# Moving the softmax division to GpSimd and keeping the gated product in PSUM

**Profile.** How to read it: one execution, slowest core, us unless ns; L and a number is a source line. 1 busy time by engine, 2 the same in 40 slices (tenths; PEclk the granted TensorE clock), 3 DMA queues, 4 the chain that set the end, 5 groups by cost and what they waited for, 6 DMA issues and landing times.

```text
span 2343.6 us, 34757 instructions
## 1 busy us (share of the span) xinstructions
PE 2287.9 (98%) x13138; PEld 2121.2 (91%) x13138; DVE 1072.9 (46%) x2392; ACT 615.3 (26%) x1348; POOL 434.2 (19%) x287
## 2 busy tenths in 40 slices
PE   5799999999999999999999999999999999999999
PEld 4699999999999899999999999999999999999998
DVE  7888989989765253322222222222222222222222
ACT  5655555555432211111111111111111111111110
POOL 2244344343352101001010010101101010010100
PEclk9799999999999999999999999999999999999999
DMA  4333333333420010001101011010100101011001
GB/s 131 77 90 98 101 101 101 88 108 101 149 82 10 1 37 1 36 1 36 37 1 36 1 37 36 1 37 1 37 22 16 37 1 37 1 36 37 1 28 54
DMA packets 27612, 107.86 MB, mean 46 GB/s; under 512 B 6368, under 2 KB 10464, under 8 KB 22272
## 3 DMA queue, kind: packets, MB, share of 16 engines
q1 hardware_dynamic: 27456, 105.62, 14.3%
HBM read 95.58 MB, written 5.31 MB: 43 GB/s over the span
## 4 chain that ended last, share of the span: by engine, by line
PE 91%; DVE 5%; issue 2%; ACT 1%; DMA 1%; DVEq 0%; POOL 0%; SPq 0%; ACTq 0%
PE psum L980 87%; PE psum L1045 2%; PE psum L1023 1%; DVE probs L772 1%; DVE probs L790 1%; DMA qk_raw<-qk 1%; DVE probs_t_lo L796 1%; DVE x L828 0%; DVE qk_split L803 0%; DVE xl L809 0%; ACT qk_split L653 0%; DVE prob_rec L785 0%; ACT probs L639 0%; DVE gated_hi L851 0%; DVE gated_lo L854 0%
## 5 line engine op out<-in xcount | busy, mean ns | idle before, releaser
L726 ACT ACTIVATE hidden_hi<-psum 128x384 fp32r<-128x384 f32 x384 | 189.0, 492 | 1309.8 <-PE psum L980 1309.7
L980 PE MATMUL psum<-xh,u_hi 128*128 128x384 f32 x1536 | 514.9, 335 | 0.0
L980 PE MATMUL psum<-xh,u_lo 128*128 128x384 f32 x1536 | 514.3, 335 | 0.0
L980 PE MATMUL psum<-xl,u_hi 128*128 128x384 f32 x1536 | 513.7, 334 | 0.0
L922 DVE SCALAR_TENSOR_TENSOR hidden_lo<-psum,hidden_hi 128x384 fp32r<-128x384 f32 x384 | 214.0, 558 | 601.3 <-ACT hidden_hi L726 601.3
L980 PE MATMUL psum<-u_hi,hidden_lo 128*128 128x512 f32 x1152 | 450.1, 391 | 0.0
L980 PE MATMUL psum<-u_lo,hidden_hi 128*128 128x512 f32 x1152 | 449.9, 391 | 0.0
L980 PE MATMUL psum<-u_hi,hidden_hi 128*128 128x512 f32 x1152 | 448.7, 390 | 0.0
L960 DVE SCALAR_TENSOR_TENSOR acc<-psum,route_p,acc 128x512 f32<-128x512 f32 x252 | 189.3, 751 | 479.5 <-PE psum L980 479.5
L593 POOL TENSOR_TENSOR u_lo<-u_raw,u_hi 128x1024 fp32r<-128x1024 f32 x64 | 153.5, 2398 | 1336.3 <-ACT u_hi L678 1329.6
L980 PEld LDWEIGHTS psum<-xh,u_hi 128*128 128x128 f32 x1536 | 288.4, 188 | 4.1 <-issue 0.2
(11 more groups left out here) (101 smaller groups left out, 2707.7 us busy)
## 6 DMA issues: line engine op xcount, KB each, us to landing
u_raw<-w_expert SPq DMA_DIRECT2D x16, 2048.0 KB, 8.1
g_raw<-w_gated SPq DMA_DIRECT2D x24, 1024.0 KB, 5.2
qk_raw<-qk SPq DMA_DIRECT2D x64, 288.0 KB, 4.7
g_raw<-w_gated SPq DMA_DIRECT2D x24, 512.0 KB, 3.6
k_hi_cum<-qk_split SPq DMA_DIRECT2D x32, 144.0 KB, 2.3
out<-acc SPq DMA_DIRECT2D x18, 256.0 KB, 2.0
v_raw<-v_main SPq DMA_DIRECT2D x32, 128.0 KB, 2.3
v_raw<-v_tail SPq DMA_DIRECT2D x32, 16.0 KB, 2.4
```

Source lines behind the costliest of these rows:

```text
L726: act.activation(HH[:, hb, f, :], bank(f, CH), ACT.Relu).then_inc(s_hh, 1)
L980: last = pe.matmul(out_ap, a, b, start=start and i == 0, stop=stop and i == len(passes) - 1)
```

**Old kernel.**

| What | Value |
|---|---|
| Time, median of 3 runs | 2345.33 us (2343.52 to 2345.54) |
| Profiled execution, its own time | 2345.35 us |
| Its span in the profile | 2343.6 us |
| TensorE matmuls busy | 2287.9 us, 98% |
| VectorE busy | 1072.9 us, 46% |
| ScalarE busy | 615.3 us, 26% |
| GpSimd busy | 434.2 us, 19% |

**Task.**

```python
scores = q @ k.T / 8 + cum[:, None] - cum[None, :]      # causal, seq 576, 32 heads of 64
attn = exp(scores - max)
attn = attn / (attn.sum(-1) + 1e-9)                      # the softmax division
x = attn @ v                                             # 2304 tokens x 512
g = x @ w_gate                                           # 512 -> 1536
val = x @ w_val
x2 = (g * sigmoid(g) * val) @ w_out                      # the gated product, then 1536 -> 512
P = exp(x2 @ w_gate2); 8 rounds of row and column scaling
out = sum over e of P[:, e] * (relu(x2 @ w1[e]) @ w2[e]) # 8 experts, 512 -> 1024 -> 512
```

**Change tried.** The product of the probabilities with the reciprocal of their sum moves from VectorE to GpSimd; VectorE keeps the sum's 1e-9 and the reciprocal (`sums`). The gated product is written back into the PSUM bank of the value product instead of into SBUF. ScalarE makes its high part out of that bank, one item earlier than VectorE did, and VectorE makes the low part out of the bank. TensorE now takes the bank again only after the low part has been made (`s_ghl` for `s_hr`), and VectorE's silu step no longer waits for the low part of the step before.

```diff
--- before.py
+++ after.py
@@ -156,9 +156,9 @@
 
 
 LAG = {"exp": (1, 1), "turned_hi": (0, 0), "x_hi": (0, 0), "sigmoid": (0, 0), "qk_hi": (0, 2),
-       "v_hi": (1, 1), "g_hi": (0, 1), "gated_hi": (2, 2), "x2_hi": (2, 2), "bias": (0, 0),
+       "v_hi": (1, 1), "g_hi": (0, 1), "gated_hi": (1, 1), "x2_hi": (2, 2), "bias": (0, 0),
        "turned_lo": (0, 1), "x_lo": (0, 1), "add": (0, 1), "norm": (2, 2), "k_lo": (3, 3),
-       "silu": (1, 1), "value": (1, 1), "gated_lo": (2, 3), "x2_lo": (2, 3),
+       "silu": (1, 1), "value": (1, 1), "gated_lo": (2, 2), "x2_lo": (2, 3),
        "q_lo": (0, 1), "v_lo": (0, 2), "g_lo": (1, 1)}
 LAGS = 4
 
@@ -571,6 +571,17 @@
             pool.tensor_tensor(WRS[:, :, NE:2 * NE], WRAW[:], WRS[:, :, 0:NE].bitcast(F32),
                                ALU.subtract).then_inc(s_rl, 1)
 
+            def norm(i, j, u):
+
+                par = j % 2
+                pool.wait_ge(s_rec, heads(i, j, NU, u + 1))
+                settle(pool)
+                for t in UNITS[u]:
+                    r = ROWS[t]
+                    p = PRB[0:r, POS[t]:POS[t] + KEYS[t]]
+                    last = pool.tensor_scalar(p, p, PREC[0:r, par, t:t + 1], None, ALU.mult)
+                last.then_inc(s_norm, 1)
+
             def q_lo(i, j):
                 pool.wait_ge(s_qkhi, heads(i, j, 1, 1))
                 par = j % 2
@@ -596,6 +607,8 @@
             q_lo(-1, 0)
 
             def work(i, lag, kind, a, b):
+                if kind == "S" and behind(i, lag, "norm"):
+                    norm(i, a, b)
                 if (kind, b) == ("S", 3) and head_exists(i, a + 1) and behind(i, lag, "q_lo"):
                     q_lo(i, a + 1)
                 if (kind, b) == ("T", 0) and behind(i, lag, "v_lo"):
@@ -687,6 +700,12 @@
                 if kind == "G" and behind(i, lag, "sigmoid"):
                     act.wait_ge(s_gp, steps(i, a, GF, b + 1))
                     act.activation(SIG[:, b, :], bank(RING + 2 * b, GC), ACT.Tanh, scale=0.5).then_inc(s_sig, 1)
+
+                if kind == "V" and behind(i, lag, "gated_hi"):
+                    act.wait_ge(s_hr, steps(i, a, GF, b + 1))
+                    if a >= 2:
+                        act.wait_ge(s_yp, steps(i, a - 2, KT, KT))
+                    act.activation(GHH[:, a % 2, b, :], bank(RING + 1 + 2 * b, GC), ACT.Copy).then_inc(s_ghh, 1)
 
                 if (kind, b) == ("S", 3) and head_exists(i, a + 1) and behind(i, lag, "qk_hi"):
                     qk_hi(i, a + 1)
@@ -775,7 +794,7 @@
                         op0=ALU.add, op1=ALU.min, accum_out=NEGMAX[0:r, par, t:t + 1])
                 last.then_inc(s_bias, 1)
 
-            def norm(i, j, u):
+            def sums(i, j, u):
 
                 par, t, r, k = j % 2, UNITS[u][0], ROWS[UNITS[u][0]], len(UNITS[u])
                 dve.wait_ge(s_exp, heads(i, j, NU, u + 1))
@@ -783,12 +802,6 @@
                     .then_inc(s_den, 1)
                 dve.wait_ge(s_den, heads(i, j, NU, u + 1))
                 dve.reciprocal(PREC[0:r, par, t:t + k], PDEN[0:r, par, t:t + k]).then_inc(s_rec, 1)
-                dve.wait_ge(s_rec, heads(i, j, NU, u + 1))
-                for t in UNITS[u]:
-                    r = ROWS[t]
-                    p = PRB[0:r, POS[t]:POS[t] + KEYS[t]]
-                    last = dve.tensor_scalar(p, p, PREC[0:r, par, t:t + 1], None, ALU.mult)
-                last.then_inc(s_norm, 1)
 
             def turned_lo(i, j, u):
                 dve.wait_ge(s_pth, heads(i, j, NU, u + 1))
@@ -828,31 +841,26 @@
                         dve.tensor_tensor(place, y, place, ALU.add).then_inc(s_ya, 1)
 
                 if kind == "S" and behind(i, lag, "norm"):
-                    norm(i, a, b)
+                    sums(i, a, b)
                 if (kind, b) == ("S", 3) and head_exists(i, a + 1) and behind(i, lag, "k_lo"):
                     k_lo(i, a + 1)
                 if kind == "G" and behind(i, lag, "silu"):
 
                     dve.wait_ge(s_sig, steps(i, a, GF, b + 1))
-                    if a > 0:
-                        dve.wait_ge(s_ghl, steps(i, a - 1, GF, b + 1))
                     dve.scalar_tensor_tensor(out=HR[:, b, :], in0=SIG[:, b, :], scalar=1.0,
                                              in1=bank(RING + 2 * b, GC), op0=ALU.add, op1=ALU.mult)\
                         .then_inc(s_gs, 1)
                 if kind == "V" and behind(i, lag, "value"):
                     dve.wait_ge(s_gs, steps(i, a, GF, b + 1))
                     dve.wait_ge(s_vp, steps(i, a, GF, b + 1))
-                    dve.scalar_tensor_tensor(out=HR[:, b, :], in0=bank(RING + 1 + 2 * b, GC), scalar=0.5,
-                                             in1=HR[:, b, :], op0=ALU.mult, op1=ALU.mult).then_inc(s_hr, 1)
-
-                if kind == "V" and behind(i, lag, "gated_hi"):
-
-                    dve.wait_ge(s_hr, steps(i, a, GF, b + 1))
-                    dve.tensor_copy(GHH[:, a % 2, b, :], HR[:, b, :]).then_inc(s_ghh, 1)
+                    val = bank(RING + 1 + 2 * b, GC)
+                    dve.scalar_tensor_tensor(out=val, in0=val, scalar=0.5, in1=HR[:, b, :],
+                                             op0=ALU.mult, op1=ALU.mult).then_inc(s_hr, 1)
+
                 if kind == "V" and behind(i, lag, "gated_lo"):
                     dve.wait_ge(s_ghh, steps(i, a, GF, b + 1))
-                    dve.tensor_tensor(GHL[:, a % 2, b, :], HR[:, b, :], GHH[:, a % 2, b, :].bitcast(F32),
-                                      ALU.subtract).then_inc(s_ghl, 1)
+                    dve.tensor_tensor(GHL[:, a % 2, b, :], bank(RING + 1 + 2 * b, GC),
+                                      GHH[:, a % 2, b, :].bitcast(F32), ALU.subtract).then_inc(s_ghl, 1)
                 if (kind, b) == ("Y", KT - 1) and a >= GS - 2 and behind(i, lag, "x2_lo"):
 
                     c = a % 2
@@ -1062,7 +1070,7 @@
                 if s == 0:
                     pe.wait_ge(s_ya, steps(i, 0, KT, 2 * f + kind + 1))
                 elif s == 1:
-                    pe.wait_ge(s_hr if kind else s_gs, steps(i, 0, GF, f + 1))
+                    pe.wait_ge(s_ghl if kind else s_gs, steps(i, 0, GF, f + 1))
                 else:
                     pe.wait_ge(s_ya, steps(i, s - 1, KT, 2 * f + kind + 1))
                 passes = []
@@ -1080,7 +1088,7 @@
                         pe.wait_ge(s_glo, groups(i, g, GP, GP))
 
                 if s < GS - 1:
-                    pe.wait_ge(s_hr if d % 2 else s_gs, steps(i, s + 1, GF, d // 2 + 1))
+                    pe.wait_ge(s_ghl if d % 2 else s_gs, steps(i, s + 1, GF, d // 2 + 1))
                 else:
                     pe.wait_ge(s_ya, steps(i, s, KT, d + 1))
                 passes = []
```

**Predicted.** TensorE was taken to bound the kernel from about 120 us, VectorE to set the first batch's pace. 2345 - 5 (joint batches) - 3 (first batch) = 2337 us, range 2324 to 2351.

**Outcome.** The edit cost 5.3% of the run time.

The kernel became slower: 2470.16 us, median of 4 runs (2467.87 to 2474.26), against 2345.43 us (2343.52 to 2346.17) before. The ratio is 1.0533, 95% interval 1.052 to 1.0546, which is about 125 us more.

A forecast was written before the change was run, and what follows sets the result against it.

The forecast's parts named there:

- a way to the slower side of 2354 us: First batch: loop through division and turn sets the pace; 14 us more, less 5; chance of slower 0.18.
- 5 us would come back: Joint batches: of some 10 us to be had in four stretches where TensorE bounds, 5 expected back.
- the added 4.9 us of a head: GpSimd's division, at most 4.9 us a head by its subtraction's time; said to fit into a first-batch head.
- queued behind the q split: First batch: the slower division on GpSimd, behind the split of q, takes back most of VectorE's 1 to 1.5 us a head.
- a net gain of 3 us: First batch: relieved VectorE gives 1 to 1.5 us a head, mostly taken back by slower division; 3 us over eight heads.
- The rival that the prediction gave: First batch: scores-to-division-to-turn loop sets the pace; about 0.9 us more in two units of each of eight heads, 14 us.
- The longer hold of the PSUM bank: Gated layer: should stay hidden, as three TensorE output tiles lie between the value product and the tile needing its bank.
- the 10 us of slack in the joint batches: Four 120 us stretches, attention with gated layer: TensorE busy 116.08 and 118.96 us in two, so some 10 us to be had.

**Why the prediction was wrong.**

The prediction was 2337 us with a range of 2324 to 2351 us, and the kernel took 2470.16 us. It named a way to the slower side of 2354 us, which was also 116 us short.

**The main cause.** TensorE turns the probabilities of a head's last unit, the 64 x 576 scores, only after they have been divided. GpSimd works in the order of its program, and the change put this division behind the split of the next head's q and behind a low part of the gated weights. In one traced head of a joint batch (attention and gated layer together) its input was ready at 217.73 us of the span, the division began at 222.89 us, and TensorE stood idle for 5.47 us. With the q split and the weights' low part placed later, and nothing else changed, the kernel took 2357.01 us in place of 2470.16, and TensorE's waits for the division between 128 and 720 us fell from 82.2 to 5.0 us, though each division took as long as before. With the division on VectorE, and a product of one column on GpSimd in its place, the kernel still took 2423.42 us. The Trainium skill, page "Perfetto Trace Analysis", section "Tensor Engine Instruction (MATMUL, LD_WEIGHTS)", says that ScalarE, VectorE and GpSimd are strict first in, first out; the trace agrees, since the division starts 5.2 us after its input, when the two operations in front are done.

**The step that failed.** The prediction said that in the joint batches 5 us would come back, and for GpSimd it asked only whether the added 4.9 us of a head fit beside what the engine had, and that for the first batch. They fit in the joint batches too, and it did not matter: GpSimd was busy 66 to 68 us of each 120. What had to be asked was what stands in front of each division in GpSimd's program, and on whom that waits. It noted that the division is queued behind the q split, but for the first batch alone, and put the wait in the joint batches at nothing; there the change lost 107 us of its 125. In the joint batches the order of the list leaves only a few us between the scores of the last unit and its turn. In that head they are used up before the q split has even begun, at 219.72 us: TensorE had finished with the third unit by 219.3 us. With the divisions of the first three groups of rows on GpSimd and only the last unit's on VectorE the kernel took 2356.85 us; with only the last on GpSimd, 2463.02 us.

**The size of the division.** It was bounded by a subtraction, 1.355 us for 512 columns. The division took 1.566 us, and a head 6.1 us where at most 4.9 us were foreseen. So the bound was too low, by 1.2 us a head. That was not the main error, since with the order mended the same divisions cost 5.0 us of waiting in all three joint batches. The Trainium skill, page "GPSIMD Engine Reference", section "4.1 Engine selection", says that operations with one input run on GpSimd at roughly the line rate; by that the product, with one tile as input, would have taken less than the subtraction of two. The trace disagrees: 1.566 us for 512 columns, some 2.5 ns a column, where the subtraction took 1.291 us in the kernel after.

**The first batch.** The prediction took VectorE, busy 18.59 us of 20, for what sets the pace, and forecast a net gain of 3 us. With only the first batch's division back on VectorE the change took 2452.86 us in place of 2470.16, so this batch lost about 17 us. With the q split and the weights' low part placed later the batch still lost 15 us: 2357.01 us with its division on GpSimd, 2341.72 on VectorE. So order is not the main thing there, and VectorE's load did not set the pace: it fell from 18.59 to 12.35 us of 20, and the batch became longer. The rival that the prediction gave, the loop from the scores through the division to the next head's scores, at 14 us, is near in size. Whether it is right in kind stays open, since a second effect is mixed in. With one division of 512 columns a head on GpSimd in the first batch the time rose from 2341.72 to 2351.96 us, and in that kernel VectorE's own division of the last unit took 1.70 us in place of 0.72, while GpSimd was busy. In the change VectorE's k split, an operation that nobody touched, took 1.63 us there in place of 1.08.

**The clock.** No term stood for it. Of the 122.5 us between the two spans, 89.0 us are idle time of TensorE and 33.5 us longer busy time for the same matmuls. After the 5.47 us wait its granted clock was 0.50, 1.2 GHz, for 3.2 us. Over the joint batches it fell from 1.00 to between 0.87 and 0.93. With the order mended the four 120 us stretches from 240 us on have a granted clock of 1.00 again.

**What was right.** The longer hold of the PSUM bank stayed hidden, and ScalarE took its new work without harm: the gated part of the change, with the division left on VectorE, took 2343.22 us, ratio 0.9993 (0.9983 to 1.0002). And the 10 us of slack in the joint batches, of which 5 were to come back, were sized well. With the first batch divided on VectorE and, later, the first three groups of rows on GpSimd and the last on VectorE, the kernel took 2339.2 us, ratio 0.9969 (0.9958 to 0.998), and TensorE's idle time from 120 to 720 us was 3.7 us in place of 9.4. That is near the time forecast, but for a change that was not the one made.

**What stays open.** The lost time is not a sum of the parts. The waits in GpSimd's queue alone cost nothing (2346.72 us when VectorE divides and GpSimd only passes the signal on), waits and the work in front 77 us, and the length of the division on top another 47 us, yet with the order mended that length costs little in the joint batches. That fits a head that has some slack and pays only for what goes beyond it; this was argued, not tested. Nor is it known why heads differ: the waits for the last unit are 5.8, 1.8, 5.5, 4.1, 2.2, 4.9 and 4.2 us in the first seven heads of one joint batch, and the same again in the next, while the list of items has only two orders that alternate.

**What to carry to other kernels.**

Before an operation goes to a less busy engine, write down what stands in front of it in that engine's program and whom those operations wait for; the idle share of the engine says nothing of that. Where work for the next round is already in its queue, place the new operation ahead of it: here two entries in the table of lags were worth 113 us. And when an engine is 93% busy, do not take its load for the limit before you have followed what the next step waits for. When two engines work at the same time, look also whether the operations that stay become longer.

**What the runs showed of the hardware that was not expected.**

A semaphore increment by GpSimd's own sequencer went out 1.1 us before the operation ahead of it in the program had ended, so a signal that is passed on in this way does not measure the queue; a product of one column did (0.285 us each), and the two kernels differ by 77 us. VectorE's product of 64 x 576, SBUF to SBUF, took 0.5 to 0.8 us in the first batch of one kernel. In that of another, where GpSimd had just begun a division beside it, it took 0.7 to 2.7 us, and one of the long ones ended 0.32 us after GpSimd's work. The product of a tile with one value per partition took 0.606, 0.927, 1.248, 1.566 us for 128, 256, 384 and 512 columns on GpSimd.
